# Turning whole query and key rows, and the outputs of two batches together, in the attention stage of a three-stage kernel

**Profile.** The page is one execution under the profiler, slowest core; times in us unless marked ns, Lnnn a source line. Parts: engine busy times, 40 slices in busy tenths (PEclk is TensorE's granted clock), DMA queues, the critical chain, the costliest instruction groups (busy, mean ns, idle before and its releaser), DMA issues.

```text
span 1014.8 us, 18284 instructions
## 1 busy us (share of the span) xinstructions
PE 997.9 (98%) x6650; PEld 920.8 (91%) x6650; DVE 610.4 (60%) x1355; ACT 445.0 (44%) x862; POOL 425.1 (42%) x349
## 2 busy tenths in 40 slices
PE   8999999999999999999999999999999999999997
PEld 7889999999988999999999889999889998899996
DVE  6788888888867455556044445554486554455543
ACT  6888888888830111113342323323343323333220
POOL 4423233232201111112456757556567765575552
PEclk9999999999999999999999999999999999999999
DMA  5232323223155555556722121121222321221201
GB/s 138 78 78 71 84 72 85 78 79 83 31 126 183 184 182 182 182 182 202 249 81 84 42 84 66 60 84 55 71 63 83 125 83 42 83 73 53 83 1 63
DMA packets 87313, 99.63 MB, mean 98 GB/s; under 512 B 18096, under 2 KB 57040, under 8 KB 87248
## 3 DMA queue, kind: packets, MB, share of 16 engines
q1 hardware_dynamic: 84960, 92.38, 30.1%
q0 software_dynamic: 2288, 6.36, 1.9%
HBM read 79.81 MB, written 6.32 MB: 85 GB/s over the span
## 4 chain that ended last, share of the span: by engine, by line
PE 93%; DVE 2%; ACT 2%; POOL 1%; issue 1%; DMA 0%; POOLq 0%; DVEq 0%
PE ps_y L1569 10%; PE ps_y L1570 10%; PE ps_y L1568 10%; PE ps_h L1595 8%; PE ps_y L1610 8%; PE ps_h L1570 7%; PE ps_h L1568 7%; PE ps_h L1569 7%; PE ps_t L1449 6%; PE ps_s L1436 4%; PE ps_o L1463 3%; PE ps_o L1464 3%; PE ps_s L1437 3%; PE ps_m L1483 2%; PE ps_m L1410 2%; PE ps_m L1396 1%
## 5 line engine op out<-in xcount | busy, mean ns | idle before, releaser
L625 POOL TENSOR_TENSOR w_lo<-w_sum,w_hi 128x1792 fp32r<-128x1792 f32 x32 | 129.8, 4078 | 62.3 <-ACT w_hi L830 62.3
L1570 PE MATMUL ps_y<-b_lo,h_hi 128*128 128x512 f32 x384 | 149.7, 390 | 0.0
L1569 PE MATMUL ps_y<-b_hi,h_lo 128*128 128x512 f32 x384 | 149.7, 390 | 0.0
L1568 PE MATMUL ps_y<-b_hi,h_hi 128*128 128x512 f32 x384 | 149.4, 389 | 0.0
L1358 DVE SCALAR_TENSOR_TENSOR Y<-ps_y,ids_all,Y 128x512 f32<-128x512 f32 x84 | 63.0, 750 | 134.9 <-PE ps_y L1570 134.9
L1568 PE MATMUL ps_h<-x_hi,w_hi 128*128 128x384 f32 x384 | 128.6, 335 | 0.0
L1570 PE MATMUL ps_h<-x_lo,w_hi 128*128 128x384 f32 x384 | 128.5, 335 | 0.0
L1569 PE MATMUL ps_h<-x_hi,w_lo 128*128 128x384 f32 x384 | 128.4, 334 | 0.0
L631 POOL TENSOR_TENSOR b_lo<-b_raw,b_hi 128x2048 fp32r<-128x2048 f32 x16 | 74.0, 4627 | 116.0 <-ACT b_hi L837 116.0
L1009 DVE TENSOR_TENSOR p_lo<-ps_t,p_hi 128x384 fp32r<-128x384 f32 x192 | 100.0, 548 | 27.1 <-ACT p_hi L750 25.6
L1000 DVE TENSOR_REDUCE neg_max<-ps_s 128x1 f32<-128x768 f32 x96 | 91.3, 951 | 14.1 <-PE ps_s L1437 13.6
(11 more groups left out here) (241 smaller groups left out, 2217.3 us busy)
## 6 DMA issues: line engine op xcount, KB each, us to landing
w_sum<-in_moe_w_dram SPq DMA_DIRECT2D x64, 256.0 KB, 3.2
b_raw<-in_moe_w_dram SPq DMA_DIRECT2D x16, 1024.0 KB, 5.2
raw_a<-in_moe_w_dram SPq DMA_DIRECT2D x8, 1024.0 KB, 5.5
raw_b<-in_moe_w_dram SPq DMA_DIRECT2D x8, 1024.0 KB, 8.0
odd_a<-in_moe_w_dram SPq DMA_DIRECT2D x8, 1024.0 KB, 6.8
odd_b<-in_moe_w_dram SPq DMA_DIRECT2D x8, 1024.0 KB, 7.8
khhT<-kqT SPq DMA_DIRECT2D x32, 192.0 KB, 3.2
raw_k<-in_k_dram SPq DMA_DIRECT2D x16, 192.0 KB, 2.4
```

What stands on the lines that cost most here:

```text
L625: g.tensor_tensor(w_lo[t][:], w_sum[t][:, 1:8], w_hi[t][:].bitcast(F32), ALU.subtract).then_inc(wlo_done[t], 1)
L1568: t_.matmul(dst, w_hi, x_hi, start=first, stop=False)
L1569: t_.matmul(dst, w_lo, x_hi, start=False, stop=False)
L1570: return t_.matmul(dst, w_hi, x_lo, start=False, stop=last)
```

**Old kernel.**

| what | value |
|---|---|
| time, median of 3 | 1015.41 us (1015.39 to 1015.49) |
| the profiled execution | 1016.57 us, span 1014.8 us |
| busy in the span: PE, DVE, ACT, POOL | 98%, 60%, 44%, 42% |
| the chain that ended last, by engine | PE 93%, DVE 2%, ACT 2%, POOL 1% |
| PE busy from 100 to 280 us | 179.55 of 180 us |
| ACT, DVE busy from 100 to 280 us | 155.53 us, 151.71 us |

**Computes.**

```python
# q, k, v: [B=2, H=8, S=768, D=64]; centroids: [8, 16, 64]
q_assign = argmax(einsum('bhsd,hcd->bhsc', q_n, c_n), -1)   # normalised rows and centroids
k_assign = argmax(einsum('bhsd,hcd->bhsc', k_n, c_n), -1)
scores = q @ k.T / sqrt(D); scores = where(q_assign == k_assign, scores, -1e9)
attn = softmax(scores) @ v                                   # -> x [1536, 512]
x = moe(x, w_gate, w1, w2)        # 8 experts, 192 tokens each, by sorted logits
out = moe2(x, domain_probs, w1, w2)  # 4 experts, weighted sum
```

**Change tried.** Queries and keys of a head come into one tile `raw_qk`, side by side, and TensorE turns 6 fp32 tiles of it (4, then 2) in place of 12 fp32r tiles. ScalarE copies them out in two instructions (a per-partition scale does the query's factor) in place of four. The cluster products are 6 in fp32 against centroids laid out as a block matrix. The split into high and low pieces follows the turn, on GpSimd, in two parts, and six DMAs in place of four lay the pieces out. The two halves of an output are no longer added by the turning product: a DMA brings one half to the partitions of the other, GpSimd adds them, the two batches of a head share a tile of 128 partitions, and one product with 144 columns turns both; only the last head keeps single turns. The order in which each engine goes through its turn is new. At the opening, three of the part transfers are issued by ScalarE, VectorE and GpSimd do the first split, GpSimd's search constants move behind the loop, and TensorE's keep-on products are counted anew. The core of the diff:

```diff
-        cenT = sb("cenT", [P, H, 2, C], F32R, att)
-        qkv = [[sb(f"raw_{n}{i}", [P, TPB, D], F32, att) for i in range(2)] for n in "qkv"]
-        q_rows = [sb(f"q_rows{i}", [P, TPB, 2, D], F32R, att) for i in range(2)]
-        k_rows = [sb(f"k_rows{i}", [P, TPB, 2, D], F32R, att) for i in range(2)]
+        cen_qk = sb("cen_qk", [P, H, 2, C], F32, att)
+        qk_scale = sb("qk_scale", [P, 1], F32, att)
+        raw_qk = [sb(f"raw_qk{i}", [P, TPB, 2, D], F32, att) for i in range(2)]
+        raw_v = [sb(f"raw_v{i}", [P, TPB, D], F32, att) for i in range(2)]
         v_rows = [sb(f"v_rows{i}", [P, TPB, 2, D], F32R, att) for i in range(2)]
-        kqT = [sb(f"kqT{i}", [P, 2 * S], F32R, att) for i in range(2)]
-        kT = [t[:, 0:S] for t in kqT]
-        qT = [t[:, S:2 * S] for t in kqT]
+        qkT = [sb(f"qkT{i}", [P, S], F32, att) for i in range(2)]
+        qkT_hi = [sb(f"qkT_hi{i}", [P, S], F32R, att) for i in range(2)]
+        qkT_lo = [sb(f"qkT_lo{i}", [P, S], F32R, att) for i in range(2)]
+        qT = [sb(f"qT{i}", [P, S], F32R, att) for i in range(2)]
...
+        def tr_columns(c):
+
+            return slice(4 * P * c, 4 * P * c + TR_TILES[c] * P)
...
+            def load_head(at):
+
+                if not live(at):
+                    return
+                n, h, b = at
+                sp.wait_ge(v_split, n - 1)
+                for j in (1, 0):
...
+            def parts(at):
+
+                if not live(at):
+                    return
+                n, h, b = at
+                hi, lo = qkT_hi[b], qkT_lo[b]
+                if isinstance(n, int) and n == 0:
+                    sp.wait_ge(first_hi, 2)
+                else:
+                    sp.wait_ge(qk_split, 2 * n + 2)
                 for a in range(2):
                     sp.dma_start(khhT[b][a * D:(a + 1) * D, :].bitcast(F32),
-                                 kT[b][0:D, :].bitcast(F32)).then_inc(parts_in[b], 16)
-                sp.dma_start(kcT[b][0:D, :].bitcast(F32), kT[b][D:P, :].bitcast(F32)).then_inc(parts_in[b], 16)
-
-            def query_part(h, b):
-
-                sp.wait_ge(tr_copied, 4 * (2 * h + b) + 4)
-                sp.dma_start(qcT[b][0:D, :].bitcast(F32), qT[b][0:D, :].bitcast(F32)).then_inc(parts_in[b], 16)
-
-            for a in range(2):
-                sp.dma_start(eye_gate[a * D:(a + 1) * D, :, D:XC],
+                                 hi[D:P, :].bitcast(F32)).then_inc(parts_in[b], 16)
+                if isinstance(n, int) and n == 0:
+                    sp.wait_ge(qk_split, 2)
+                    sp.dma_start(kcT[b][0:D, :].bitcast(F32), lo[D:P, :].bitcast(F32)).then_inc(parts_in[b], 16)
+                else:
+                    for dst, src in ((qcT[b][0:D, :], hi[0:D, :]), (kcT[b][0:D, :], lo[D:P, :]),
+                                     (qT[b][0:D, :], hi[0:D, :]), (qT[b][D:P, :], lo[0:D, :])):
+                        sp.dma_start(dst.bitcast(F32), src.bitcast(F32)).then_inc(parts_in[b], 16)
+
...
+            def far_half(at, u):
+
+                if not live(at) or is_last(at):
+                    return
+                n, h, b = at
+                sp.wait_ge(oT_done, 2 * n + u + 1)
+                near_, far = slice(b * D, (b + 1) * D), slice((1 - b) * D, (2 - b) * D)
+                sp.dma_start(oT_far[u][near_, :], oT[u][far, :]).then_inc(far_in[u], 16)
+
+            def turn(h, b):
+
+                now, later, after = near(h, b, 0), near(h, b, 2), near(h, b + 1, 2)
+                opening = is_second(later[0])
+                if not opening:
+                    load_head(after)
...
-                g.tensor_tensor(k_rows[b][:, :, 0, :], rk[:], ones_q, ALU.mult).then_inc(pool_hi, 1)
-                pool.wait_ge(pool_hi, 3 * n - 2)
-                g.tensor_tensor(k_rows[b][:, :, 1, :], rk[:], k_rows[b][:, :, 0, :].bitcast(F32),
-                                ALU.subtract).then_inc(rows_split, 1)
-                g.tensor_tensor(q_rows[b][:, :, 0, :], rq[:], ones_q, ALU.mult).then_inc(pool_hi, 1)
-                pool.wait_ge(pool_hi, 3 * n - 1)
-                g.tensor_tensor(q_rows[b][:, :, 1, :], rq[:], q_rows[b][:, :, 0, :].bitcast(F32),
-                                ALU.subtract).then_inc(rows_split, 1)
...
+            def low_piece(at, c):
+
+                n, h, b = at
+                cs = tr_columns(c)
+                at_least(pool, pool_hi, 2 * n + c - 1)
+                at_least(pool, parts_in[b], 96 * h)
+                g.tensor_tensor(qkT_lo[b][:, cs], qkT[b][:, cs], qkT_hi[b][:, cs].bitcast(F32),
+                                ALU.subtract).then_inc(qk_split, 1)
+
+            def hi_piece(at, c):
+
+                n, h, b = at
+                cs = tr_columns(c)
+                tiles = [P, TR_TILES[c], P]
+                pool.wait_ge(tr_copied, 2 * n + c + 1)
+                at_least(pool, parts_in[b], 96 * h)
+                g.tensor_tensor(qkT_hi[b][:, cs].rearrange("p (a m) -> p a m", m=P),
+                                qkT[b][:, cs].rearrange("p (a m) -> p a m", m=P),
+                                spread(ones_t[:, 0:TR_TILES[c]], 2, tiles), ALU.mult).then_inc(pool_hi, 1)
...
+            def halves_sum(at, u):
+
+                if not live(at) or is_last(at):
+                    return
+                n, h, b = at
+                rows_b = slice(b * D, (b + 1) * D)
+                if u == 0:
+                    pool.wait_ge(qk_split, 2 * n + 5)
+                elif u == 1:
+                    pool.wait_ge(v_split, n + 3)
+                pool.wait_ge(far_in[u], 16 * (n + 1))
+                at_least(pool, bt_full, 2 * h + u - 1)
+                g.tensor_tensor(oT_pair[u][rows_b, :], oT[u][rows_b, :], oT_far[u][rows_b, :],
+                                ALU.add).then_inc(o_summed, 1)
+                pool.wait_ge(o_summed, 2 * n + u + 1)
+
+            def turn(h, b):
+                now, later = near(h, b, 0), near(h, b, 2)
+                ahead = live(later) and not is_second(later[0])
+                if ahead:
+                    hi_piece(later, 0)
+                    low_piece(later, 0)
+                halves_sum(now, 0)
+                if ahead:
+                    hi_piece(later, 1)
+                    low_piece(later, 1)
+                    split_values(later)
+                halves_sum(now, 1)
...
-                src = tr_bank(n, c)
-                act.wait_ge(tr_full, 3 * n + c + 1)
+                act.wait_ge(tr_full, 2 * n + c + 1)
                 if c == 0:
-                    at_least(act, s_full, TPB * (n - 1))
-                    s.copy(kqT[b][:, 0:4 * P], src).then_inc(tr_copied, 1)
-                elif c == 1:
-                    s.copy(kqT[b][:, 4 * P:6 * P], src[:, 0:2 * P]).then_inc(tr_copied, 1)
-                    s.mul(kqT[b][:, 6 * P:8 * P], src[:, 2 * P:4 * P], SCALE).then_inc(tr_copied, 1)
-                else:
-                    s.mul(kqT[b][:, 8 * P:12 * P], src, SCALE).then_inc(tr_copied, 1)
+                    at_least(act, cl_full, n - 1)
+                    at_least(act, qk_split, 2 * n - 2)
+                s.activation(qkT[b][:, tr_columns(c)], tr_bank(n, c)[:, 0:TR_TILES[c] * P], ACT.Identity,
+                             scale=qk_scale[:]).then_inc(tr_copied, 1)
...
             def turn(h, b):
                 now, soon, later = (near(h, b, d) for d in range(3))
+                opening = is_second(later[0])
                 exp_tile(now, 5)
+                if not opening:
+                    copy_tr(later, 0)
+                hi_half(now, 5, 0)
                 hi_half(now, 4, 1)
-                hi_half(now, 5, 0)
-                opening = is_second(later[0])
-                if opening:
-                    copy_own_q(later)
                 exp_tile(soon, 0)
                 if not opening:
-                    copy_tr(later, 0)
+                    copy_tr(later, 1)
                 take_oT(now, 0)
                 hi_half(now, 5, 1)
                 hi_half(soon, 0, 0)
-                if not opening:
-                    copy_tr(later, 1)
                 exp_tile(soon, 1)
+                hi_half(soon, 1, 0)
                 hi_half(soon, 0, 1)
                 exp_tile(soon, 2)
-                hi_half(soon, 1, 0)
-                if not opening:
-                    copy_tr(later, 2)
                 hi_half(soon, 1, 1)
+                hi_half(soon, 2, 0)
                 exp_tile(soon, 3)
-                hi_half(soon, 2, 0)
+                take_oT(now, 1)
+                copy_far_k(later)
                 hi_half(soon, 2, 1)
+                hi_half(soon, 3, 0)
                 exp_tile(soon, 4)
-                take_oT(now, 1)
-                if not opening:
-                    copy_own_q(later)
-                hi_half(soon, 3, 0)
-                copy_far_k(later)
+                copy_own_q(later)
                 hi_half(soon, 3, 1)
                 hi_half(soon, 4, 0)
...
-            def cluster_sums(at):
```

(201 more changed lines are left out.)

251 lines of the change are left out of this document (107 added, 144 removed).

**After the run.** Run time went up by 1.0%.

The changed kernel takes 1027.33 us (median of four, 1021.73 to 1029.74) against 1015.45 us (1015.39 to 1016.26): ratio 1.0102, interval 1.0072 to 1.0131. It is slower, by about 1%, where 15 us less were forecast.

What follows compares the result with a forecast made beforehand. TensorE was taken as the bound: 1.25 us saved a turn, 18 to 20 us over 14 to 16 turns, plus 1 to 3 us at the opening, minus 4 to 5 us, gave 15 us less: 1000 us, between 993 and 1009.

Steps and rivals of the forecast that it cites:

- That TensorE was the bound, so that its savings come off the time: Attention loop: TensorE, busy 179.55 of 180 us, sets the time; ScalarE (155.53) and VectorE (151.71) stay below it.
- The savings on TensorE: Each turn of the attention loop: less transposing work on TensorE, 1.25 us a turn, 18 to 20 us for 14 to 16 turns.
- The row turns: Query and key transposes on TensorE: twelve fp32r, about 1.1 us, become six fp32 of 0.57 us, 0.5 us less a turn.
- the cluster products: Own-cluster products on TensorE in each turn: they keep 12 records, so nothing was counted for them.
- The output turns: Output transposes on TensorE: two of 0.83 us a turn become one group of 0.9 us, 0.75 us less.
- That the pieces land at about 15 us of a turn of 16: Transfers of query and key pieces in the loop: they land just before the next scores need them.
- the landing: Each of the six transfers of query and key pieces: lands about 2.9 us after issue.
- the strongest way to the other side: Pieces late by 2 us each turn, GpSimd waiting for the output half: turn 17.5 us, about 1020 us; slower had chance 0.08.
- That the last score tile, moved closer to its use, costs 0.3 us a turn: Last score tile, about 2 us before its probabilities are turned: maximum and exponential hardly fit, 4 to 5 us lost in all.
- That the opening gains 1 to 3 us: Opening before the loop: TensorE no longer waits for GpSimd's rows and constants, 1 to 3 us less.

**Why the prediction was wrong.**

**The main cause.** The change took about 1.1 us of work a turn from TensorE, and put a path through transfers and GpSimd in its place that lasts as long as the old turn. TensorE's share of the turn went from 17.1 us (99.8% busy, turn 17.15 us) to 16.0 us (148.76 of 160 us, turn 17.23 us), but the turn did not follow, because the first scores of each head wait 0.9 us on average (9.2 us in ten turns) for the last of the six transfers that lay out the high and low pieces of queries and keys. The path to them runs: transfer of the output half, sum on GpSimd, split of the second part of the pieces, six issues of about 0.6 us, a landing of 4.2 us. With only the order on GpSimd turned round, so that the pieces no longer stand behind the sum of the output halves, the kernel took 1019.5 us in place of 1024.5 us and the turn 16.88 us; with four of the six transfers issued before the last low piece, 0.74 us earlier, it took 1018.2 us, with a turn of 16.89 us.

**That TensorE was the bound, so that its savings come off the time.** True before, and the wrong base for the sum. Under TensorE's 17.1 us the changed kernel has two more bounds of nearly the same length. The path of the pieces gives 17.23 us. Behind it is ScalarE's stretch at the end of a turn (output copy, four cluster copies of 0.48 us, two casts, an exponential), which holds 16.88 us: with the cluster copies cut from 384 to 32 columns and the pieces early, the turn was 16.40 us and the kernel 1012.3 us; with the copies cut alone, 1024.3 us, no gain. The prediction weighed busy totals (ScalarE 155.5 of 180 us before) and concluded that ScalarE would stay below TensorE. A share of 86% says nothing of a serial stretch that TensorE must wait for.

**The savings on TensorE.** 1.25 us a turn were forecast, the busy time shows 17.1 less 16.0, about 1.1 us. The row turns and the cluster products came as said (0.57 us for six fp32 transposes, still 1.26 us for the clusters). The output turns came out right by luck. The two of the old turn were both put at 0.83 us, but one of them took 0.62 us; the new one was put at 0.9 us and took 0.64 us. The saving was forecast as 0.75 us and was 0.8.

**That the pieces land at about 15 us of a turn of 16.** This is the step that failed. The six transfers were expected just in time, 1 us before the first scores need them; in fact the last came 0.9 us on average after TensorE was ready. The one term that was named, the landing, was too small: each transfer was taken to land 2.9 us after issue, which is what the first two show, and the last of six landed after 4.2 us. The trace before already had 3.4 us for the third transfer in a row. The rest of the path had no numbers: SyncE takes 0.52 to 0.65 us for each issue, 3.8 us for the six, and the high and low piece of the second part take another 1.4 us behind a sum of 1.0 us. The prediction named this very path as the strongest way to the other side (2 us late, a turn of 17.5 us, 1020 us), for the right reason, that GpSimd waits for the output half. It gave a slower kernel a chance of 0.08. The turn of 17.23 us stayed below its 17.5, and the time of 1024 to 1027 us went past its 1020, so that number holds other losses too.

**That the last score tile, moved closer to its use, costs 0.3 us a turn.** Too much. In the loop of the changed kernel no product of TensorE is listed as waiting for the exponential of this tile; with the pieces early and ScalarE's copies cut, it waited 0.1 us a turn for it. Moved forward again, with the pieces early, the tile made the kernel 7.3 us slower (1026.8 against 1019.5 us), but that is a cost of the new place.

**That the opening gains 1 to 3 us.** TensorE's wait for GpSimd's rows did go: around 50 us there is no gap of 1.68 us any more. But the six transfers stand on the way to the first scores here as well (1.06 us at 47.19 us), TensorE waits 1.94 us at 72.33 us, and a stretch at the lower clock follows, in which value products start 0.32 us apart in place of 0.17 us. The chain behind the 1.94 us goes through the weights of the last mixture stage, which VectorE prepares from 67.84 to 70.54 us, ahead of a score maximum. The kernel before does the same work from 68.99 us on, and TensorE waits 1.17 us there, with no lower clock behind it. At the seventh of the 16 turns the changed kernel was 1.6 us behind in one execution and 3.9 us in another.

**What was not in the sum.** The last turns. They have no rows left to turn and their order was rewritten: from the last head's first scores to the next stage it takes 25.8 us, where it took 23.6 us. TensorE's listed waits in between grew from 0.7 to 2.1 us; the longest is 0.84 us for VectorE's low parts of the probabilities (`p_lo`), and another is 0.47 us for its output product. The loss is there with early pieces too (26.0 us), so the path of the pieces is not its cause; whether it is the new order was not tried. Together with the opening, where the kernel with early pieces is 2.7 us behind at the seventh of the 16 turns, it is most of why that kernel stays at 1.0034 of the time before although its turn is 0.27 us shorter.

The changed kernel spread over 8 us in its first four executions, where the one before stays within 1.3 us. Run again it spread over 2.4 us, with the wait for a transfer in every turn, and over 2.2 us with early pieces and without that wait. The cause of the wide spread stays open.

**What to carry to other kernels.**

An engine that is busy for 99% of a stretch is the bound, but its savings are worth only what the next bound leaves. Before work is taken off it, lay every chain between two of its waits end to end, with the issue time of each transfer and the landing time of the last one behind all the others, and ask how long the second and third longest are. When a change moves work from the bound into transfers, put on the engine's queue first what TensorE needs soonest, and leave what has slack behind it.

**What was not expected of the hardware.**

- Part of what six transfers cost where there were four lay in their issue. SyncE took 0.52 to 0.65 us for each of 192 KB, so the last was issued 3.2 us after the first. The Trainium skill, "DMA: Bandwidth & Descriptors", section "Issuing engines are not separate DMA queues", says that issuing on several engines saves only the sequencer's time, and that this is usually small beside the transfer. Here this time was 3.8 us of a path that set the turn; issuing on a second engine inside the loop was not tried.
- The last of six transfers issued together landed after 4.2 us (4.1 to 4.3), the first after 2.9 us; a 96 KB transfer with nothing ahead of it landed after 2.1 us.
- A sum on 64 partitions by 384 elements took GpSimd 1.00 us in its records, as long as the subtraction on 128 partitions by 384 before (1.00 us): half the partitions, no less time.
